# Attention's outputs turned into rows on VectorE instead of TensorE, and stored in four transfers

**Profiler page.** The page is one execution under the profiler, slowest core; times in us unless marked ns, Lnnn a source line. Parts: engine busy times, 40 slices in busy tenths (PEclk is TensorE's granted clock), DMA queues, the critical chain, the costliest instruction groups (busy, mean ns, idle before and its releaser), DMA issues.

```text
span 963.8 us, 16746 instructions
## 1 busy us (share of the span) xinstructions
PE 946.2 (98%) x5941; PEld 776.0 (81%) x5942; DVE 485.7 (50%) x759; ACT 410.1 (43%) x657; POOL 247.9 (26%) x279
## 2 busy tenths in 40 slices
PE   7999999999999999999999999999999999999997
PEld 5878877888888888887788888888888888888886
DVE  2487684222222222234756875456687545766453
ACT  1435522222222222233666654356665435564442
POOL 3435426655334765200220001032000200000001
PEclk7999999999999999999999999999999999999999
DMA  7788496656335656211442334464123445222342
GB/s 256 244 288 315 188 196 190 238 197 210 118 125 171 202 193 249 65 47 68 161 157 66 88 89 152 142 208 131 68 86 90 152 142 164 89 87 88 100 133 74
DMA packets 51721, 145.19 MB, mean 151 GB/s; under 512 B 6204, under 2 KB 6372, under 8 KB 47540
## 3 DMA queue, kind: packets, MB, share of 16 engines
q1 hardware_dynamic: 30160, 85.50, 27.8%
q0 software_dynamic: 11504, 40.74, 12.8%
q10 hardware_dynamic: 9972, 17.89, 5.3%
HBM read 100.81 MB, written 34.90 MB: 141 GB/s over the span
## 4 chain that ended last, share of the span: by engine, by line
PE 94%; DMA 2%; issue 1%; DVE 1%; ACT 1%; POOL 0%; SPq 0%; POOLq 0%; ACTq 0%; DVEq 0%
PE bank L1738 27%; PE bank L1740 26%; PE bank L1739 26%; PE bank L1622 2%; PE bank L1777 2%; PE bank L1648 2%; DMA qk_in<-qk 2%; PE bank L1657 1%; PE bank L1600 1%; PE bank L1638 1%; PE bank L1609 1%; PE bank L1863 1%; PE bank L1668 1%; PE bank L1682 1%; PE bank L1689 0%
## 5 line engine op out<-in xcount | busy, mean ns | idle before, releaser
L1740 PE MATMUL bank<-w_hi,act_lo 128*128 128x512 f32 x384 | 150.3, 391 | 0.0
L1738 PE MATMUL bank<-w_hi,act_hi 128*128 128x512 f32 x384 | 150.1, 391 | 0.0
L1739 PE MATMUL bank<-comb_lo,act_hi 128*128 128x512 f32 x384 | 150.0, 391 | 0.0
L1738 PE MATMUL bank<-mix_hi,w_hi 128*128 128x512 f32 x336 | 131.8, 392 | 1.8 <-ACT h_sum L835 0.8
L1740 PE MATMUL bank<-mix_hi,comb_lo 128*128 128x512 f32 x336 | 131.6, 392 | 0.0
L1739 PE MATMUL bank<-mix_lo,w_hi 128*128 128x512 f32 x336 | 131.0, 390 | 0.0
L835 ACT ACTIVATE w_hi<-comb 128x1024 fp32r<-128x1024 f32 x96 | 96.0, 1002 | 75.9 <-PE bank L1740 73.2
L784 POOL DMA_INDIRECT out<-f_out,token_idx x24 | 26.1, 1088 | 385.7 <-ACT f_out L835 303.0
L1497 DVE TENSOR_TENSOR comb_lo<-comb,w_hi 128x1024 fp32r<-128x1024 f32 x48 | 58.7, 1224 | 72.5 <-ACT w_hi L835 71.8
L1162 DVE TENSOR_TENSOR hT_lo<-bank,hT_hi 128x512 fp32r<-128x512 f32 x52 | 35.8, 691 | 117.8 <-ACT hT_hi L835 117.8
L1503 DVE TENSOR_TENSOR h_sum<-bank,h_sum 128x512 f32<-128x512 f32 x72 | 49.5, 689 | 78.9 <-PE bank L1740 78.7
(11 more groups left out here) (238 smaller groups left out, 1642.1 us busy)
## 6 DMA issues: line engine op xcount, KB each, us to landing
comb<-w_comb SPq DMA_DIRECT2D x24, 1024.0 KB, 5.1
comb<-w_out SPq DMA_DIRECT2D x48, 512.0 KB, 3.6
qk_in<-qk SPq DMA_DIRECT2D x24, 512.0 KB, 5.0
raw<-w SPq DMA_DIRECT2D x24, 512.0 KB, 6.3
weights<-raw POOLq DMA_DIRECT2D x16, 512.0 KB, 4.1
w_comb<-mix_in POOLq DMA_DIRECT2D x8, 1024.0 KB, 4.3
y_slots<-y_out ACTq DMA_DIRECT2D x26, 256.5 KB, 4.3
v_in<-v SPq DMA_DIRECT2D x24, 256.0 KB, 5.6
```

The source lines that it names most:

```text
L1738: mm(dst, hi, w_hi, start=first, stop=False, skip_group_check=skip)
L1739: mm(dst, hi, w_lo, start=False, stop=False, skip_group_check=skip)
L1740: return mm(dst, lo, w_hi, start=False, stop=last, skip_group_check=skip)
```

**Timings so far.**

| What | Value |
|---|---|
| median of 3 runs | 963.59 us |
| profiled execution, its own time | 965.33 us |
| its span | 963.8 us |
| TensorE busy (PE) | 946.2 us, 98% |
| VectorE busy (DVE) | 485.7 us, 50% |
| ScalarE busy (ACT) | 410.1 us, 43% |
| GpSimd busy (POOL) | 247.9 us, 26% |
| mean granted TensorE clock | 0.994 |

**Reference program.**

```python
# attention: 4 batches, 8 heads, 768 steps, head size 64
for t in range(S):
    state = gamma * state + einsum('bhd,bhe->bhde', k[:, :, t], v[:, :, t])
    y[:, :, t] = scale * einsum('bhd,bhde->bhe', q[:, :, t], state)
x = y.transpose(0, 2, 1, 3).reshape(3072, 512)
# experts: 8 of them, 512 -> 1024 -> 512
logits = x @ w_gate + modality_bias[modality_id]
e_idx = argmax(logits, axis=1)
out[mask_e] = gate_w[mask_e] * (relu(x[mask_e] @ w1[e]) @ w2[e])
# feed-forward: 512 -> 2048 -> 512
h = x @ w_in
result = (h * sigmoid(1.702 * h)) @ w_out
```

**Change tried.** The transposes on TensorE (`rows`), their PSUM bank and ScalarE's copy of it go. VectorE transposes each 32x32 block of a tile of `xT` where it stands; that leaves 32 lanes for each quarter of the columns, and so a tile is stored by four transfers instead of one. The columns of a row in DRAM are in another order by this, so that `turn_rows` reads every fourth column, and the rows of `w1` are put in the fitting order ahead of the launch. In the last tiles the places of the store and of the transpose differ from those in the loop.

```diff
+SQ = 32
+SEGS = P // SQ
@@ GpSimd, before each gather from x_rows
-            for stored in x_stored: hold(stored, DMA_INC * EARLY // 2)
+            for stored in x_stored: hold(stored, SEGS * DMA_INC * EARLY // 2)
...
@@ ScalarE
             def store_x(t):
-                act.wait_ge(x_done, t + 1)
-                wait(act, x_stored[t % 2], DMA_INC * (t // 2))
-                copy(x_out[:, t % 2, :].rearrange("p (i a d) -> p a i d", a=2, d=D),
-                     ps_x[:, :].rearrange("p (a i d) -> p a i d", a=2, d=D)).then_inc(x_copied, 1)
-                act.wait_ge(x_copied, t + 1)
-                act.dma_start(x_rows[t * P:(t + 1) * P, :], x_out[:, t % 2, :]).then_inc(x_stored[t % 2], DMA_INC)
+                act.wait_ge(x_turned, t + 1)
+                for i in range(SEGS):
+                    lanes = slice(i * SQ, (i + 1) * SQ)
+                    act.dma_start(x_rows[t * P:(t + 1) * P, i * P:(i + 1) * P].rearrange("(s j) e -> j s e", j=SQ),
+                                  x_out[lanes, t % 2, :].rearrange("j (s e) -> j s e", s=SEGS)).then_inc(
+                        x_stored[t % 2], DMA_INC)
...
             store_x(TILES - 2)
-            store_x(TILES - 1)
             act.wait_ge(diff_ready, 1)
             nc.scalar.activation(r_exp[:, :, :], r_diff[:, :, :], ACT.Exp).then_inc(exp_ready, 1)
+            store_x(TILES - 1)
@@ VectorE
+            def turn_x(t):
+                dve.wait_ge(xT_copied, 2 * t + 2)
+                wait(dve, x_stored[t % 2], SEGS * DMA_INC * (t // 2))
+                at_t = slice((t % TRIPLE) * P, (t % TRIPLE + 1) * P)
+                nc.vector.transpose(x_out[:, t % 2, :].rearrange("p (s i c) -> p c s i", s=SEGS, c=DC),
+                                    xT[:, (t // TRIPLE) % 2, :, at_t].rearrange("p c (s j) -> p c s j", j=SQ)).then_inc(
+                    x_turned, 1)
...
                 if t % CHUNKS < CHUNKS - 1:
                     copy_state(t)
+                if t > 1:
+                    turn_x(t - 2)
                 if t in EARLY_SPLIT_AT:
                     first_lo(EARLY_SPLIT_AT[t])
...
+            turn_x(TILES - 2)
             x_lo(0)
...
             tt(before_tile[:, :, :], cum[:, :, :], hot[:, :, :], ALU.subtract).then_inc(hot_ready, 1)
+            turn_x(TILES - 1)
@@ TensorE
                 for d in range(DC):
-                    last = turn(ps_gT[:, d, :], xg[:, buf, d * P:(d + 1) * P], identity)
+                    last = turn(ps_gT[:, d, :], xg[:, buf, :].rearrange("p (n c) -> p c n", c=DC)[:, d, :], identity)
...
-            def rows(t):
-                pe.wait_ge(xT_copied, 2 * t + 2)
-                wait(pe, x_copied, t)
-                at_t = slice((t % TRIPLE) * P, (t % TRIPLE + 1) * P)
-                for d in range(DC):
-                    last = turn(ps_x[:, d * P:(d + 1) * P], xT[:, (t // TRIPLE) % 2, d, at_t], identity)
-                last.then_inc(x_done, 1)
...
-                if t > 1:
-                    rows(t - 2)
...
-            rows(TILES - 2)
             parts(TILES // TRIPLE - 1)
-            rows(TILES - 1)
...
             at_slot = slot_at(0)
-            pe.wait_ge(x_copied, TILES)
             up(0, 0, at_slot, True)
@@ host
-        "mod_bias": moe_modality_bias, "w1": moe_w1, "w2": moe_w2,
+        "mod_bias": moe_modality_bias,
+        "w1": moe_w1.reshape(NE, 2, 2, 2, D, FE).transpose(0, 3, 1, 2, 4, 5).reshape(NE, DM, FE),
+        "w2": moe_w2,
```

**Effect.** Change in run time: +8.9%.

The changed kernel takes 1050.23 us (median of 6 runs, 1042.11 to 1054.04), the kernel before 963.94 us in the same comparison. The ratio is 1.0887, interval 1.0842 to 1.0932: slower by 86.3 us.

The account below looks back on a forecast made before the run. The prediction took ScalarE's strict order in the attention tile loop as the bound: 40, 2 and 8 us make 50 us, less 8 us of slack leaves 42, hence 1005 us; range 984 to 1030 us.

Parts of the forecast that it names:

- order on ScalarE: Attention tile loop: store of tile t-2, awaiting VectorE's transpose, stands before tile t's xT copy; chain 6.1 us against 4.0.
- the clock: Attention stage: a TensorE that waits a third of each tile may lose its clock; no size given.
- two terms of the round: ScalarE's chain per tile: the transpose at 0.65 us and four issues at 1.32 us.
- 0.65 us for the transpose: VectorE transpose in each tile's chain, queued behind the state copy; estimated as half the two masks.
- 4 times 0.33, 1.32 us, for the issues: Four store issues on ScalarE replace one in each tile's chain, at 0.33 us each.
- The round of 6.1 us: Attention tile chain from the end of the scores, masks through next scores plus semaphores: 6.1 us against 4.0 before.
- The slack of 8 us: Weight tiles and tiles with early routing, where VectorE is already late: slack hides some 8 us of the 50 us.
- the sum of its terms, 50 us: Over 22 attention tiles: 40 us from 19 tiles, 2 from three chunk starts, 8 from eight weight copies.
- the forecast 42: Attention stage: net loss of 42 us, the 50 us of terms less some 8 us of slack, giving 1005 us.
- TensorE's turning: Attention tiles: removing 14.5 us of turning into rows gains only 0.2 us in 19 tiles and 0.5 us in three.
- the step of four: Turning of gathered rows on TensorE: reading every fourth column keeps the instruction count; given no cost.

**Why the prediction was wrong.**

The change made the kernel slower by 86 us, 963.9 to 1050.2 us (ratio 1.0887). The prediction said slower, by 41 us, with a range up to 1030 us. The mechanism that it named is the one that was found; its size came out at less than half.

**The main cause, order on ScalarE.** The prediction said that the store of tile t-2, which stands on ScalarE ahead of the xT copy of tile t, would now wait for VectorE's transpose, itself behind the state copy of tile t, and so put transpose and issues into the loop that links one tile to the next. That holds. The wait of the state products for the xT copy went from 0.4 to 53.9 us, and the experts' first product, which follows the attention stage, starts 71.5 us later (194.10 against 122.56 us). With the store issued one round later, and every added instruction kept, the kernel took 991.7 us: 58.5 of the 86.3 us came back, part of them by the clock (below). That ScalarE takes its stream strictly in turn is also what the Trainium skill states (PSUM — Partial Sum Buffer, section Engine vs sequencer instructions). The trace agrees: the outputs lay ready at 26.2 us, and the copy began at 29.25 us, as the fourth issue ended.

**The step that failed: the sizes of two terms of the round.** The prediction took 0.65 us for the transpose, as half of the two masks. It took 1.10 us (24 of them, 26.3 us): the rows had no transpose, and a tensor operation of the same 128x512 shape was no measure for one. It took 4 times 0.33, 1.32 us, for the issues, from a single issue of the kernel before. The four took 1.76 to 1.90 us in 20 of the 24 tiles and up to 3.3 us, 42.6 us over the 22 rounds between the second tile and the last, 1.93 in the mean. Together this is 1.06 us more a round; over 22 rounds 23 us. The round of 6.1 us that was forecast measured 6.94 us at the full clock. With one issue instead of four (and each tile's blocks left unsorted) the kernel took 1000.3 us, 49.9 us less. Some 33 of these are the issues' own time (1.5 us in 22 rounds), so the four issues are the costliest part that the change put into the chain; this does not add to the gain by order, since both take from the same wait.

**A second failed step: the clock, named and put at nothing.** The prediction said that an idle TensorE might lose its clock, and its sum had no term for it. TensorE did lose it: the granted clock, 1.00 before, lay between 0.75 and 1.00 in the mean of each 20 us stretch from 20 to 180 us (between the levels of 1.2 and 2.4 GHz), and the mean of a scores product rose from 283 to 332 ns. With twelve idle products put into each wait the mean went back to 283 ns, and the kernel took 1041.0 us, 9.2 us less, although these products took 2.84 us a tile and held up one tile by 2.4 us themselves. So at least 9 us of the loss are the clock's, a consequence of the waits and no cause of its own. With the later store alone the mean clock of the whole kernel is 0.983 against 0.967, so that part of its gain is the clock's too.

**Left out: the tail.** The prediction looked at the tile loop alone, and 10.6 us are lost behind the experts' first product. There a transpose waits for a store of its buffer, and a fill of 2.3 MB goes out just ahead of the last stores; in the changed kernel one of these took 15.9 us to land, and VectorE's routing work stood 5.7 us for it. ScalarE, with the last store's issues in its stream, reached the experts' first hidden half late, and TensorE stood 4.5 us for that. The collision is old, only the waiter is new: in the kernel before, the last two stores took 16.7 and 16.5 us behind the same fill, and no engine waited for them. With the loop's order mended this wait came to 14.1 us and stood open: when the fill was made to wait as well, the time went from 991.7 to 976.5 us. With the changed kernel's own order the same wait of the fill gave 1044.6 us, a gain of 5.6 us that is not clear of the spread.

**The slack of 8 us is not refuted.** From the sum of its terms, 50 us, the prediction took 8 us for tiles in which VectorE was late before. With the measured sizes the sum is 50 + 23 = 73 us, and the first product of the experts came 71.5 us later; but this match is luck, since the sum has no clock in it and the 71.5 us have. Slack there was: the 22 rounds took 95.6 us before, where the prediction's own 19 times 4.0 and three times 4.8 give 90.4. Put side by side, the forecast 42, the sizes 23, the clock at least 9 and the loss behind the attention stage 10.6 make 85 us of the 86.3. These are estimates, each good to a few us (the round measured 0.2 us under the sum of its terms), so the split is no closer than that.

**Right: TensorE's turning was worth little.** The prediction put the gain of taking 14.5 us of transposes off TensorE at 0.2 us in most tiles. No run takes them out alone, but the rounds ahead of the routing work show the net gain: with the store one round later and the fill made to wait, the six rounds from the second tile's xT copy to the eighth's took 24.1 us (22.39 to 46.48 us) against 25.5 before (23.78 to 49.32 us), both at the full clock. That is 0.24 us a round.

**Right: the step of four.** The prediction gave it nothing. Alone on the kernel before, it took 965.5 us against 965.0 (ratio 1.0010, 0.9997 to 1.0022), although each weight load with the step takes 207 ns instead of 139. The Trainium skill (SBUF — State Buffer, section Door 1: The DMA port swizzle) says that SBUF is read in lines of 16 bytes and that each access which crosses to a new line pays; four floats are such a line. The load times agree with that in direction; the products beside hide it here.

**Open: the last 12.2 us.** With store and fill moved the kernel took 976.5 us, 12.2 us more than before (ratio 1.0118, interval 1.0095 to 1.0142). In the profiled executions 6.2 us are lost before the experts' first product (128.75 against 122.56 us) and 6.4 us behind it. The first part lies in the rounds from the eighth tile on, those with routing work and with the splitting of weights: 78.3 us against 70.1 for sixteen rounds. From 60 to 100 us VectorE is busy 36.0 of 40 us there against 31.8 before, and the DMA share is 0.97 against 0.92, so either may be the limit there; no run tells them apart, and no run looks into the 6.4 us behind.

**What to carry to other kernels.**

Before work is moved from one engine to another, write down the order of each engine's stream and follow the loop from one tile to the next: an instruction that only stores an old tile costs its full wait when it stands ahead of the copy which the next tile needs. Let a store trail its producer by a round. When a buffer's reuse begins to wait for a store, look for large transfers that go out just before it; and price a transfer split into four by four issues on the engine that issues them, at their length in a group, not at the length of one.

**What the runs showed of the hardware.**

- A 32x32 block transpose of 128x512 float32 on VectorE, written with a step of four, takes 1.07 to 1.12 us, 1.10 in the median. The Trainium skill (VectorE: DVE Perf Modes, section The three transpose paths) gives 311 ns for 128x128 in bf16; four times that, 1.24 us, is an estimate for a tile of this shape if float32 cost the same, and the trace's 1.10 us lies 11% under it.
- An issue of a 64 KB transfer from ScalarE is no cheaper than one of 256 KB: 0.31 us at the least and 0.46 us in the median for each of the four, against 0.33 us for the single one of the kernel before, and again 0.33 us when the changed kernel stored a tile by one transfer. The longest took 1.61 us.
- The weight loads of 128x128 float32 in the turning of gathered tiles take 139 ns with neighbouring columns and 204 to 209 ns with a step of four.
- The stores of 64 KB land 1.6 us after their issue at the least and 3.4 us in the median; one issued with a 2.3 MB transfer under way took 15.9 us, and two of 256 KB in the kernel before 16.5 and 16.7 us.
